# Second projection of eight experts, turned and done as seven block products over two units

**Trace summary.** How to read it: one execution, slowest core, us unless ns; L and a number is a source line. 1 busy time by engine, 2 the same in 40 slices (tenths; PEclk the granted TensorE clock), 3 DMA queues, 4 the chain that set the end, 5 groups by cost and what they waited for, 6 DMA issues and landing times.

```text
span 2075.1 us, 29005 instructions
## 1 busy us (share of the span) xinstructions
PE 2056.7 (99%) x10873; PEld 1848.4 (89%) x10873; DVE 1339.2 (65%) x2478; ACT 754.2 (36%) x1714; POOL 246.6 (12%) x319
## 2 busy tenths in 40 slices
PE   9999999999999999999999999999999999999999
PEld 7889888998988998898898899899888899999998
DVE  6755766666656666666665666665666777676666
ACT  5642235333333333333333333323343444443332
POOL 1740011011000001101000001100112010010000
PEclk9999999999999999999999999999999999999999
DMA  6400111111111111111111111101110344555553
GB/s 209 140 1 21 44 44 44 44 49 46 52 58 58 44 44 44 44 48 44 54 51 64 44 44 44 44 21 36 57 46 26 115 169 175 191 198 196 197 200 112
DMA packets 107288, 164.00 MB, mean 79 GB/s; under 512 B 8624, under 2 KB 67728, under 8 KB 107152
## 3 DMA queue, kind: packets, MB, share of 16 engines
q1 hardware_dynamic: 107152, 162.15, 23.3%
HBM read 135.38 MB, written 26.74 MB: 78 GB/s over the span
## 4 chain that ended last, share of the span: by engine, by line
PE 95%; DVE 3%; ACT 1%; issue 1%; POOL 0%; DMA 0%; SPq 0%; DVEq 0%; ACTq 0%
PE ps L1399 30%; PE ps L1400 30%; PE ps L1398 30%; PE ps L1353 2%; PE ps L1324 1%; PE ps L1340 1%; DVE acc L1085 1%; PE ps L1315 0%; DVE acc L1081 0%; PE ps L1460 0%; PE ps L1363 0%; DVE wa_lo L1023 0%; PE ps L1482 0%; DVE h_lo L1101 0%; DVE x_lo L1012 0%
## 5 line engine op out<-in xcount | busy, mean ns | idle before, releaser
L1398 PE MATMUL ps<-x_hi,wa_hi 128*128 128x384 f32 x1596 | 538.6, 337 | 8.6 <-ACT h_sum L777 5.9
L1399 PE MATMUL ps<-x_lo,wa_hi 128*128 128x384 f32 x1596 | 537.2, 337 | 0.0
L1400 PE MATMUL ps<-x_hi,wa_lo 128*128 128x384 f32 x1596 | 535.8, 336 | 0.0
L1085 DVE SCALAR_TENSOR_TENSOR acc<-ps,plan,acc 128x512 f32<-128x512 f32 x504 | 375.8, 747 | 152.0 <-PE ps L1400 149.9
L1400 PE MATMUL ps<-w_hi,h_lo 128*128 128x512 f32 x1152 | 456.2, 396 | 0.0
L1399 PE MATMUL ps<-w_lo,h_hi 128*128 128x512 f32 x1152 | 454.4, 394 | 0.0
L1398 PE MATMUL ps<-w_hi,h_hi 128*128 128x512 f32 x1152 | 448.7, 390 | 2.3 <-DVE w_lo L1035 1.4
L1398 PEld LDWEIGHTS ps<-x_hi,wa_hi 128*128 128x128 f32 x1596 | 300.3, 188 | 33.2 <-ACT h_sum L777 8.4
L813 ACT ACTIVATE h_hi<-h_sum 128x384 fp32r<-128x384 f32 x288 | 151.3, 525 | 476.4 <-DVE h_sum L1095 476.4
L1399 PEld LDWEIGHTS ps<-x_lo,wa_hi 128*128 128x128 f32 x1596 | 300.3, 188 | 22.2
L1400 PEld LDWEIGHTS ps<-x_hi,wa_lo 128*128 128x128 f32 x1596 | 300.1, 188 | 0.0
(11 more groups left out here) (137 smaller groups left out, 2210.4 us busy)
## 6 DMA issues: line engine op xcount, KB each, us to landing
raw<-stream SPq DMA_DIRECT2D x180, 256.0 KB, 2.9
wb_hi<-kept_hi SPq DMA_DIRECT2D x18, 896.0 KB, 4.4
wb_lo<-kept_lo SPq DMA_DIRECT2D x18, 896.0 KB, 6.4
wa_hi<-kept_hi SPq DMA_DIRECT2D x17, 896.0 KB, 4.6
wa_lo<-kept_lo SPq DMA_DIRECT2D x17, 896.0 KB, 6.8
half_raw<-stream SPq DMA_DIRECT2D x48, 128.0 KB, 2.6
kept_hi<-half_hi SPq DMA_DIRECT2D x24, 256.0 KB, 2.4
kept_lo<-half_lo SPq DMA_DIRECT2D x24, 256.0 KB, 2.8
```

Of the source, the lines that this page charges most:

```text
L1085: ins = nc.vector.scalar_tensor_tensor(acc[:, tok, :], y, plan[:, tok, e:e + 1], acc[:, tok, :], ALU.mult, ALU.add)
L1398: nc.tensor.matmul(out_ap, a_hi, b_hi, start=first, stop=False, **free)
L1399: nc.tensor.matmul(out_ap, a_hi, b_lo, start=False, stop=False, **free)
L1400: return nc.tensor.matmul(out_ap, a_lo, b_hi, start=False, stop=last, **free)
```

**Timings so far.**

| | before |
|---|---|
| time, median of 3 | 2076.48 us (2074.85 to 2076.78) |
| profiled execution, span | 2075.1 us |
| PE busy | 2056.7 us (99%) |
| DVE busy | 1339.2 us (65%) |
| ACT busy | 754.2 us (36%) |
| POOL busy | 246.6 us (12%) |
| PE's share of the chain that ended last | 95% |
| DMA, mean | 79 GB/s |

**Task.**

```python
x = attention(q, k, v)                       # (2304, 512)
logits = x @ w_gate                          # (2304, 8)
P = sinkhorn(exp(logits - logits.max()))     # 8 rounds, rows and columns
out = np.zeros((N, D), dtype=np.float32)
for e in range(8):
    h = np.maximum(x @ w1[e], 0.0)           # (2304, 1024)
    ye = h @ w2[e]                           # (2304, 512)
    out += P[:, e:e + 1] * ye
rms = np.sqrt(np.mean(out * out, axis=-1, keepdims=True) + 1e-06)
xn = out / rms * rms_g
g = xn @ w_gate2
return silu(g) * (xn @ w_val) @ w_out        # (2304, 512)
```

**Patch.** The experts' second projection now has the weights as the stationary side and gives y turned (512 features x tokens). Two units together are one product of 2 x 2 blocks, done as seven block products over two steps: 84 matmuls with 384 columns where two steps had 72 with 512. For this the hidden blocks of each step are made into seven operands (three differences and one more on GpSimd, seven splits into high and low), and the second weights get block sums too. The plan is multiplied into the hidden blocks, two blocks of three on GpSimd with a copy of the plan spread over partitions, the fourth block in VectorE's relu; VectorE adds each block product (128 x 768) to a turned accumulator. Only one pair's x is on chip; the next pair's is loaded from DRAM block by block, every two steps, and a step's unit alternates between two that stay for six steps. The last layer needs no transposes of its input; its scales are spread by matmuls with ones. The first pair's input of the last layer, prepared before within the experts' steps, is now prepared after them.

```diff
+UNITS_MOE = E * FC // 2
+HALVES = UNITS_MOE // 2
+ROUND = 2 * TP
+MOE = HALVES * ROUND
+DOUBLES = MOE // 2
...
+DN_EVEN = [(O_A11, 0), (O_A11, 1), (O_S3, 0), (O_S3, 1), (O_S2, 0), (O_S2, 1), (O_A22, 0)]
+DN_ODD = [(O_A22, 1), (O_S1, 0), (O_S1, 1), (O_A12, 0), (O_S4, 0), (O_S4, 1), (O_A12, 1)]
...
+        def load_x(d, o):
+            sp.dma_start(x_hi[:, 0, o].bitcast(fp32).rearrange("p c n -> p (c n)"), kept_xh[d % TP][:, o, :])\
+                .then_inc(x_loaded[o], 16)
+            sp.dma_start(x_lo[:, 0, o].bitcast(fp32).rearrange("p c n -> p (c n)"), kept_xl[d % TP][:, o, :])\
+                .then_inc(x_loaded[o], 16)
...
+        def wd_sum(hf, j, o):
+            w = wd_raw[j]
+            a, b, op = {O_S1: (O_S3, O_A22, ALU.add), O_S3: (O_A11, O_S3, ALU.subtract),
+                        O_S2: (O_S1, O_A11, ALU.subtract), O_S4: (O_A12, O_S2, ALU.subtract)}[o]
...
+        def scale(s, o):
+            v = h_part(hs_raw, s, o)
+            if expert_of(s) == 0:
+                pool.wait_ge(added, 3 * s + {O_B11: 1, O_B22: 2, O_B21: 3}[o])
+                ins = nc.gpsimd.tensor_scalar(v, v, 0.0, None, ALU.max)
+            else:
+                pool.wait_ge(plan_loaded[s // 2 % 2], 16 * ((s // 2 - 2 * TP) // 2 + 1))
+                pool.wait_ge(relu_done, 3 * (s - 4 * TP) + {O_B11: 1, O_B22: 2, O_B21: 3}[o])
+                ins = nc.gpsimd.tensor_tensor(v, v, plan_at(s, 0 if o != O_B22 else 1), ALU.mult)
+            ins.then_inc(h_summed, 1)
+        def h_sum(s, o):
+            a, b = {O_T1: (O_B12, O_B11), O_T3: (O_B22, O_B12), O_T2: (O_B22, O_T1), O_T4: (O_B21, O_T2)}[o]
+            pool.wait_ge(h_summed, NPROD * s + {O_T1: 1, O_T3: 2, O_T2: 3, O_T4: 6}[o])
+            if o in (O_T1, O_T3):
+                pool.wait_ge(c12_done, s + 1)
+            if o != O_T3 and h_freed(s, o):
+                pool.wait_ge(dn_done, h_freed(s, o))
+            nc.gpsimd.tensor_tensor(h_part(hs_raw, s, o), h_part(hs_raw, s, a), h_part(hs_raw, s, b), ALU.subtract)\
+                .then_inc(h_summed, 1)
...
+        def moe_step(s):
+            hf, place = half_of_step(s), s % ROUND
+            if s:
+                h_sum(s - 1, O_T2)
+                scale(s - 1, O_B21)
+                h_sum(s - 1, O_T4)
+            scale(s, O_B11)
+            if s == 0:
+                for k in range(4):
+                    x_sums(2, k)
+            if place == ROUND - 1 and hf + 1 < HALVES:
+                for k in range(4):
+                    w1_sum(2 * hf + 2, k)
+            if place == 0 and s:
+                for k in range(4):
+                    w1_sum(2 * hf + 1, k)
+            if place == 2:
+                for j in range(2):
+                    wd_sum(hf, j, O_S4)
+            scale(s, O_B22)
+            if place == 1:
+                for j in range(2):
+                    for o in (O_S1, O_S3, O_S2):
+                        wd_sum(hf, j, o)
+            if split_at(s) is not None:
+                for k in range(4):
+                    half_sum(split_at(s), k)
+            scale_first(s)
+            if s == SQUARES[0]:
+                sum_squares(0)
+            if s == SQUARES[0] + 1:
+                root(0)
+            h_sum(s, O_T1)
+            h_sum(s, O_T3)
...
+        def relu(s, o):
+            if expert_of(s):
+                act.wait_ge(added, 3 * s + {O_B11: 1, O_B22: 2, O_B21: 3}[o])
+                v = h_part(hs_raw, s, o)
+                nc.scalar.activation(v, v, ACT.Relu).then_inc(relu_done, 1)
+        def high(s, o):
+            act.wait_ge(h_summed, NPROD * s + SUM_COUNT[o])
+            nc.scalar.activation(h_part(hs_hi, s, o), h_part(hs_raw, s, o), ACT.Copy).then_inc(h_hi_done, 1)
...
         def moe_step(s):
...
+            hf, place = half_of_step(s), s % ROUND
+            next_unit = None
+            if place == ROUND - 1 and hf + 1 < HALVES:
+                next_unit = 2 * hf + 2
+            if place == 0 and s:
+                next_unit = 2 * hf + 1
+            if s:
+                relu(s - 1, O_B21)
+                high(s - 1, O_T1)
+                high(s - 1, O_T3)
             snap(s, 0)
...
             if s == 1:
...
+                x_high(2, 3)
+                x_high(2, 4)
+            if s:
+                high(s - 1, O_T2)
+                high(s - 1, O_B21)
+            snap(s, 1)
+            if s == 1:
+                x_high(2, 5)
+                x_high(2, 6)
+            relu(s, O_B11)
+            if s:
+                high(s - 1, O_T4)
+            high(s, O_B11)
+            if next_unit is not None:
+                w1_high(next_unit, O_A11)
+                w1_high(next_unit, O_A12)
+            if place == 1:
+                wd_high(hf, O_A11)
+            if place == 2:
+                wd_high(hf, O_S2)
+                wd_high(hf, O_A22)
+            snap(s, 2)
+            if s == 0:
+                for o in range(3):
                     x_high(2, o)
...
+            relu(s, O_B22)
+            high(s, O_B22)
+            if next_unit is not None:
+                for o in range(2, NPROD):
+                    w1_high(next_unit, o)
+            if place == 1:
+                wd_high(hf, O_S3)
+            if place == 2:
+                wd_high(hf, O_S1)
+                wd_high(hf, O_S4)
+                wd_high(hf, O_A12)
+            if split_at(s) is not None:
+                for o in range(NPROD):
+                    half_high(split_at(s), o)
...
+        def gather(d, o):
+            p = d % TP
+            i, t = DN_BLOCK[o]
+            v, src = acct[:, p, 2 * i:2 * i + 2, t, :], dn_banks(o)
+            dve.wait_ge(dn_done, NPROD * d + DN_COUNT[o])
...
+                ins = nc.vector.tensor_tensor(v, src, v, ALU.add)
+            ins.then_inc(dn_added, 1)
...
+        def keep_c12(s):
+            dve.wait_ge(prod_done, NPROD * s + O_S4 + 1)
...
+                ins = nc.vector.scalar_tensor_tensor(dst, z_bank, 0.0, plan_at(s, 1), ALU.max, ALU.mult)
+            ins.then_inc(c12_done, 1)
...
+        def low(s, o):
+            dve.wait_ge(h_hi_done, NPROD * s + HIGH_COUNT[o])
+            readers = {O_B11: O_T1, O_T1: O_T2, O_B22: O_T2, O_T2: O_T4, O_B21: O_T4}.get(o)
+            if readers is not None:
+                dve.wait_ge(h_summed, NPROD * s + SUM_COUNT[readers])
+            nc.vector.tensor_tensor(h_part(hs_lo, s, o), h_part(hs_raw, s, o), h_part(hs_hi, s, o).bitcast(fp32),
+                                    ALU.subtract).then_inc(h_ready, 1)
...
+        def weights(s, k):
+            hf, place = half_of_step(s), s % ROUND
+            unit = None
+            if place == ROUND - 1 and hf + 1 < HALVES:
+                unit = 2 * hf + 2
+            if place == 0 and s:
+                unit = 2 * hf + 1
+            if unit is not None:
+                for o in ((O_A11, O_A12), range(2, NPROD))[k]:
+                    w1_low(unit, o)
+            if place == 2:
+                for o in ((O_S2, O_A22), (O_S1, O_S4, O_A12))[k]:
+                    wd_low(hf, o)
+            if k == 1 and split_at(s) is not None:
+                for o in range(NPROD):
+                    half_low(split_at(s), o)
...
         def moe_step(s):
...
+            d, even = s // 2 - 1, s % 2 == 0
+            if s:
+                low(s - 1, O_T3)
+            if even and d >= 1:
+                gather(d - 1, O_A12)
+            if s:
+                low(s - 1, O_T1)
+                low(s - 1, O_B22)
             add(s, 0)
...
+            if s:
+                low(s - 1, O_T2)
+                low(s - 1, O_B21)
+                low(s - 1, O_T4)
             small_work(s, 0)
...
+            if d >= 0:
+                if even:
+                    gather(d, O_A11)
+                else:
+                    gather(d, O_A22)
+                    gather(d, O_S1)
+            weights(s, 0)
+            if s == 1:
+                x_low(2, 3)
+                x_low(2, 4)
             small_work(s, 1)
...
             add(s, 1)
             if s == 1:
+                x_low(2, 5)
+                x_low(2, 6)
+            small_work(s, 2)
+            if d >= 0 and even:
+                gather(d, O_S3)
+            keep_c12(s)
+            if d >= 0 and not even:
+                gather(d, O_S4)
+            weights(s, 1)
+            small_work(s, 3)
+            if s == 0:
                 for o in range(3):
                     x_low(2, o)
...
+            if d >= 0 and even:
+                gather(d, O_S2)
+            add(s, 2)
+            low(s, O_B11)
+            if s % ROUND == 1:
+                wd_low(half_of_step(s), O_A11)
+                wd_low(half_of_step(s), O_S3)
...
+        def moe_end():
+            s, d = MOE - 1, DOUBLES - 1
+            low(s, O_T3)
+            gather(d - 1, O_A12)
+            low(s, O_T1)
+            low(s, O_B22)
+            gather(d, O_A11)
+            low(s, O_T2)
+            low(s, O_B21)
+            low(s, O_T4)
+            gather(d, O_S3)
```

(269 more changed lines are left out.)

841 lines of the change are left out of this document (447 added, 394 removed).

**Forecast.** The prediction took TensorE's matmul spacing in the experts' layer as the bound: 2076 - 99 (fewer matmul microseconds) + 48 (waits) + 12 (last layer's start), about 2037 us, range 1988 to 2100.

**Effect.** Run time went up by 13.1%.

The kernel takes 2348.18 us (2344.69 to 2351.51); the kernel before took 2075.66 us. The ratio is 1.131, with a 95% interval of 1.130 to 1.133: it is slower by 272 us. The forecast was 2037 us (1988 to 2100).

A forecast was written before the change was run, and what follows sets the result against it.

The forecast's parts named there:

- seven splits and four block operations at 0.56 to 0.59 us: VectorE, experts' step of 14.6 us: these plus 3.5 additions at about 1.03 us come to some 10 us.
- weight blocks at 2.9 us in three steps of six: VectorE, experts' layer: weight blocks add another 2.9 us in three steps of every six.
- They still fit: Experts' layer: the work added to VectorE and GpSimd fits in a step of 14.6 us, but in order and chained.
- The price of TensorE's work: Experts' layer: 0.174 us per 384-column matmul; two steps fall from 31.3 to 29.2 us, removing about 99 us over 48 double steps.
- The guess of 3 us of waits in a round for the in-order chain: TensorE waits on relu, plan, difference, high, snap: 3 us in each of 16 six-step rounds, together 48 us.
- The strongest way to the other side: VectorE waits for GpSimd's weight sums, three steps a round 3 us over: 144 us lost, about 2125 us; slower overall 0.27.
- The start of the last layer: Where the last layer begins, the first pair's four sums and splits are no longer ready ahead: 12 us bare.

**Why the prediction was wrong.**

I forecast 2037 us, 2% faster; the kernel became 13% slower (2348 us against 2076).

**The main cause.** VectorE's splits subtract one SBUF block from another, and such an operation is held up when it begins while GpSimd reads SBUF. The change raises GpSimd's work in a round of six steps from 9.4 to 61.2 us and gives VectorE more of just these splits (of hidden blocks 42 in a round instead of 18). With the splits made to take one operand from PSUM, and the work of GpSimd and all other engines left as it was, the kernel took 2125 us instead of 2348 us: 224 of the 272 us of the slowdown. With GpSimd's work on hidden blocks cut and the splits left in SBUF it took 2079 us.

**The step that failed** is the one that priced VectorE: "seven splits and four block operations at 0.56 to 0.59 us", weight blocks at 2.9 us in three steps of six, and "They still fit". The prices were read where GpSimd was busy 12% of the span, and used for a step in which the same paragraph kept it busy more than half of the time. Measured after: a hidden split 741 ns in the mean (544 alone, 1206 with GpSimd busy throughout), weight splits of 128x256 682 and 786 ns instead of some 415, and those of 128x128 572 instead of 282. VectorE's busy time in a round became 84.4 us, of the 87.7 us that TensorE needs; with the splits unhindered it is 63.4 us. The forecast's own terms come to some 69 us (six times 10 and three times 2.9), so the amount of work was not priced too low: what had no term is that the two engines hold each other up. With so little room left on an engine that works its list in order, most of this was passed on to TensorE: taking 21 us from VectorE's time in a round took 17.3 us from the round.

By the Trainium skill, page "SBUF — State Buffer", section "Who interferes with whom", a VectorE instruction with two SBUF inputs contends with a GpSimd instruction that reads SBUF, and not with one that only writes it, while one with at most one SBUF input, outside the 2-port perf modes, does not contend. The runs agree in all three: a split took 1206 ns beside GpSimd's arithmetic against 544 alone, 0.56 us beside its fills, and 547 ns with one operand in PSUM.

**The trace before held the sign.** There the split of a block from SBUF and the split of a block from PSUM are the same line of code with nearly the same median, but not the same maximum (columns: minimum, median and maximum in ns, first and last start):

```profile
L1101 DVE SCALAR_TENSOR_TENSOR h_lo<-h_sum,h_hi x288: 535/558/1335, 116.0 to 1644.8; 128x384 fp32r<-128x384 f32 x144
L1101 DVE SCALAR_TENSOR_TENSOR h_lo<-ps,h_hi x96: 535/556/558, 123.3 to 1640.3; 128x384 fp32r<-128x384 f32 x96
```

Of the 288 splits of the first line, 255 met an idle GpSimd and took 556 ns in the mean; the 33 that began while GpSimd worked took 814 ns, and each ended 0.41 to 0.42 us after GpSimd's operation did. That was rare before, and the change made it common.

**What held.** The price of TensorE's work: 0.174 us for a matmul, 87.7 us for a round against 93.9 before, so TensorE's own work did shrink by the 99 us. The guess of 3 us of waits in a round for the in-order chain wasn't far off either: with the splits unhindered a round takes 91.9 us, 4.2 more than its matmuls. What the guess left out is 17.3 us a round: 12.0 us of gaps, and 4.6 us of matmuls at wider spacing, most of them at the lower clock after the long gaps.

**The strongest way to the other side** was named as VectorE waiting for GpSimd's weight sums in three steps of six: 144 us, about 2125 us in all (its terms, 2076 - 99 + 144 + 12, give 2133). The weights are indeed where most of the loss lies: unhindered weight splits alone bring 176 us. But waiting for the sums isn't the mechanism. The sums stayed in that run, and with all splits unhindered VectorE's splits of first weights still waited 54 us for them (49 us in the kernel after), in a kernel faster by 224 us. Nor were the losses in three steps alone: every step of the six ran over.

**The start of the last layer** was mis-sized. From step 90 on the kernel loses 52 us against before (40.2 up to the last layer and 12.0 in it), where I had counted 12 us bare; the matmuls of the last block products (14.6 us) and one more round of stretched splits are in the 52. The first expert's twelve steps, which by the same price of matmuls should have gained 12 us, lost 17.5; the run with splits from PSUM left most of them as they were, and lost 18.7 there. In the trace TensorE stood idle 30 us between 110 and 336 us (5 us in the same steps before), 10.0 us of it ahead of the matmuls that sum the plan's columns, which wait for VectorE. Why these two stretches lost was not tried.

**The forecast would have failed without the hold-up too.** With the splits unhindered the kernel still took 2125 us, 49 us above the kernel before and above the forecast's range. Against the kernel before, that run gains 26 us in steps 24 to 89 and loses 31 us in the first twenty-four steps and 44 us from step 90 on. It left the splits of the first ten steps and the last four as they were, so a part of these losses can still be the hold-up; the rest of the cause stays open.

**Loads of x** from DRAM, up to 204 GB/s in a round, cost nothing: with a sixth of each load the kernel took 2352 us.

**What to carry to other kernels.**

A duration read from a trace holds for the neighbours that it had there. Before work is moved to an idle engine, look at the same operation's median beside its maximum, and at what the second engine was doing in the long ones. On VectorE an operation with both inputs in SBUF that begins while GpSimd computes on SBUF blocks is not slowed by a fixed factor: here it ended 0.41 us (128x384), 0.28 us (128x256) or 0.15 us (128x128) after GpSimd's operation, so short ones lose by the largest factor (128x128: 280 ns alone, 962 in the mean where GpSimd was at work when they began). An operation with one input in PSUM kept its own price (547 ns). When a change fills the helpers of a bound engine to nine tenths (84 of 88 us here), its gain has to be compared with what they can no longer absorb.

**What the hardware showed that was not expected.**

- A split of 128x384 with both inputs in SBUF goes from 544 ns to at most 1369 ns in the stretch read, by waiting for the end of the GpSimd operation that it finds running; a GpSimd operation that begins during the split doesn't lengthen it (545 ns). GpSimd's subtraction of the same size takes 1141 ns in the mean, and 1037 where VectorE's splits take an input from PSUM. In a round the hold-up cost VectorE 21.0 us of busy time and GpSimd 5.0.
- Waits are paid for twice when they are long: after gaps of 3.66 and 3.79 us 27 matmuls of a round start 0.32 us apart at the lower clock, 27 x 0.146 = 3.9 us a round. With the splits reading PSUM, a round of 91.9 us had no gap over 2.0 us, and its granted clock was 1.00.
